# Query and key preparation in six units, with the hash rows written straight into the score stacks

**Profile.** The page is one execution under the profiler, slowest core; times in us unless marked ns, Lnnn a source line. Parts: engine busy times, 40 slices in busy tenths (PEclk is TensorE's granted clock), DMA queues, the critical chain, the costliest instruction groups (busy, mean ns, idle before and its releaser), DMA issues.

```text
span 929.8 us, 13504 instructions
## 1 busy us (share of the span) xinstructions
PE 889.1 (96%) x4998; PEld 775.9 (83%) x4998; DVE 394.9 (42%) x751; ACT 414.2 (45%) x698; POOL 307.9 (33%) x208
## 2 busy tenths in 40 slices
PE   7999999999998699999999999999999999999997
PEld 5667666666656689999999999999889899999996
DVE  6876776676855722222222222222333333333222
ACT  5767667667665034344343444422453323333222
POOL 3201100000610145685655656579753200100100
PEclk9999999999999799999999999999999999999999
DMA  6772473364303123757656544353532110000000
GB/s 162 176 175 62 116 176 83 94 153 103 101 31 114 37 83 113 249 166 223 193 183 201 173 155 162 117 175 113 185 124 68 45 34 23 34 0 1 35 0 35
DMA packets 69269, 103.98 MB, mean 112 GB/s; under 512 B 33268, under 2 KB 35316, under 8 KB 69204
## 3 DMA queue, kind: packets, MB, share of 16 engines
q1 hardware_dynamic: 54112, 72.75, 27.2%
q0 software_dynamic: 5488, 15.51, 5.3%
q10 hardware_dynamic: 9604, 14.88, 4.7%
HBM read 64.61 MB, written 20.81 MB: 92 GB/s over the span
## 4 chain that ended last, share of the span: by engine, by line
PE 86%; DVE 8%; issue 2%; ACT 2%; DMA 1%; POOL 1%; SPq 0%; ACTq 0%; DVEq 0%; POOLq 0%
PE psS L889 15%; PE psS L1041 15%; PE psS L1056 10%; PE psS L907 7%; PE psV L764 7%; PE psT L750 5%; PE psS L737 5%; PE psV L1056 5%; PE psV L907 4%; PE psM L907 4%; DVE W L1112 3%; PE psM L721 2%; PE psT L922 1%; ACT probT L1461 1%; PE psT L868 1%
## 5 line engine op out<-in xcount | busy, mean ns | idle before, releaser
L539 POOL TENSOR_TENSOR W<-staged,W 128x1024 fp32r<-128x1024 f32 x80 | 191.5, 2395 | 127.0 <-ACT W L1528 108.3
L889 PE MATMUL psS<-xT_hi,W 128*128 128x416 f32 x512 | 142.4, 359 | 1.1 <-DVE xT_lo L1315 1.1
L1041 PE MATMUL psS<-x2T_hi,W 128*128 (+1 forms) x512 | 132.6, 340 | 0.0
L1452 ACT ACTIVATE prob<-psS,exp_arg 128x768 f32<-128x768 f32 x96 | 95.4, 994 | 27.6 <-DVE exp_arg L1121 27.3
L1118 DVE TENSOR_REDUCE neg_max<-psS 128x1 f32<-128x768 f32 x96 | 91.5, 953 | 36.3 <-PE psS L737 35.5
L1321 DVE SCALAR_TENSOR_TENSOR hT_lo<-psS,hT_hi 128x416 fp32r<-128x416 f32 x64 | 37.9, 592 | 156.4 <-ACT hT_hi L1521 156.4
L1461 ACT ACTIVATE probT<-psT 128x768 f32<-128x768 f32 x96 | 77.9, 812 | 56.0 <-PE psT L750 54.4
L1041 PEld LDWEIGHTS psS<-x2T_hi,W 128*128 128x128 f32 x512 | 93.1, 188 | 5.2 <-POOL W L539 0.4
L534 POOL TENSOR_TENSOR W<-staged,ones_col 128x1024 fp32r<-128x1024 f32 x13 | 24.6, 1894 | 214.5 <-PE psS L737 132.5
L737 PE MATMUL psS<-W 128*128 128x384 f32 x384 | 91.2, 360 | 4.2 <-ACT prob L1452 3.4
L889 PEld LDWEIGHTS psS<-xT_hi,W 128*128 128x128 f32 x512 | 92.9, 189 | 2.3 <-issue 1.2
(11 more groups left out here) (258 smaller groups left out, 1406.5 us busy)
## 6 DMA issues: line engine op xcount, KB each, us to landing
staged<-in_moe_w SPq DMA_DIRECT2D x64, 512.0 KB, 3.6
ys_dram<-x_sb ACTq DMA_DIRECT2D x68, 208.0 KB
W<-q_hi SPq DMA_DIRECT2D x30, 192.0 KB, 3.4
W<-k_hi SPq DMA_DIRECT2D x30, 192.0 KB, 3.7
staged<-in_moe_w_in SPq DMA_DIRECT2D x8, 512.0 KB, 3.5
staged<-in_moe_w_out SPq DMA_DIRECT2D x8, 512.0 KB, 3.6
v_raw<-in_v SPq DMA_DIRECT2D x8, 384.0 KB, 4.5
x_dram<-x_sb SPq DMA_DIRECT2D x2, 1536.0 KB, 7.0
```

The costliest lines, as they stand in the source:

```text
L539: nc.gpsimd.tensor_tensor(W[:, at + BLOCK:at + BLOCK + CH], staged[:, n % 2], W[:, at:at + CH].bitcast(F32), ALU.subtract).then_inc(s_spli ...
L889: mm = nc.tensor.matmul(psS[:, 0, f % 2, 0:TM], W[:, at:at + P], x[:, t % 2, c], start=c == 0 and n == 0, stop=c == DC - 1 and n == 2)
L1041: mm = nc.tensor.matmul(psS[:, 0, f % 2, 0:GN], W[:, at:at + P], x[:, bass.ds(buf + c * GN, GN)], start=c == 0 and n == 0, stop=c == DC - ...
L1452: nc.scalar.activation(prob[:, o, :].rearrange("p (a c) -> p a c", a=2), psS[:, o, :, 0:HALF], ACT.Exp, bias=exp_arg[:, o, 0:1], scale=exp ...
```

**Starting point.**

- time, median of 3 runs: 931.55 us (930.76 to 932.51)
- profiled execution: time, span: 931.59 us, 929.8 us
- PE busy over the span: 889.1 us (96%)
- DVE, ACT, POOL busy: 394.9, 414.2, 307.9 us
- PE busy in 154.78 to 188.57 us, one pair of heads: 31.87 of 33.79 us
- DVE, ACT, POOL busy there: 23.57, 23.02, 0.00 us
- granted TensorE clock there: 1.00

**Computes.**

```python
q_bits = (np.einsum('bhsd,dk->bhsk', q, proj) > 0).astype(np.int64)
k_bits = (np.einsum('bhsd,dk->bhsk', k, proj) > 0).astype(np.int64)
q_bucket = np.sum(q_bits * powers, axis=-1)
k_bucket = np.sum(k_bits * powers, axis=-1)
mask = q_bucket[:, :, :, None] == k_bucket[:, :, None, :]
scores = scale * np.matmul(q, k.transpose(0, 1, 3, 2))
scores = np.where(mask, scores, -1000000000.0)
...
x = _moe_ref(x=x, **moe_kwargs)
return _moe2_ref(x=x, **moe2_kwargs)
```

**Change tried.** A pair is now prepared in six units: for q, then for k, two that turn a half and one that hashes both halves. ACT copies each turned half, unrounded, into a new tile `turned`. One hash unit multiplies `turned` in plain fp32 by a hash matrix of 64 columns, one matmul for each half, into the two halves of psM's partitions. GpSimd rounds `turned` into the high part and subtracts for the low part. DVE no longer writes low parts; it writes 12 mask rows a head and half ("planes") into the stacks, four pieces a side, and in its order they stand behind the statistics of the step. The first k unit waits until the four q planes are out of psM. In a steady pair the q planes come after the DVE statistics issued in the rounds of step 2 and step 3, two each; in the first pair all four come at step 3. GpSimd first builds the new matrices and zeroes the unused stack rows. The DMAs move wider pieces, and the loads of raw q and k are issued apart. The very first pair of heads is prepared as before.

```diff
+    UNIT_STEPS = {0: 0, 1: 1, 2: 2, 4: 3, 5: 4, 6: 5}
+    FIRST_STEPS = {1: 0, 2: 1, 3: 2, 4: 3, 5: 4, 6: 5}
+    PLANES = {2: (0, 1), 3: (2, 3), 6: (4,), 7: (5, 6), 8: (7,)}
+    FIRST_PLANES = {3: (0, 1, 2, 3), 6: (4,), 7: (5, 6), 8: (7,)}
...
@@ SyncE
                 for hi, lo, s, u in ((q_hi, q_lo, s_stq, 2), (k_hi, k_lo, s_stk, 4)):
-                    sp.wait_ge(s_ud, UNITS * pr + u)
+                    if pr:
+                        sp.wait_ge(s_qklo, 4 * (pr - 1) + u)
+                    else:
+                        sp.wait_ge(s_ud, u)
                     for hh in range(0 if pr else 1, 2):
                         rows, slot = slice(hh * D, (hh + 1) * D), 2 * (pr % 2) + hh
-                        moves = (((QA, 0, hi), (QA, 1, hi), (QB, 0, lo)), ((KA, 0, hi), (KA, 1, lo), (KB, 0, hi)))[u // 2 - 1]
-                        for which, at, src in moves:
-                            sp.dma_start(stack(slot, which)[at * D:(at + 1) * D].bitcast(F32), src[rows].bitcast(F32)).then_inc(s, 16)
+                        if u == 2:
+                            upper, lower, which = q_parts[rows].bitcast(F32), hi[rows].bitcast(F32), QA
+                        else:
+                            upper, lower, which = hi[rows, None, :].bitcast(F32).to_broadcast([D, 2, S]), lo[rows].bitcast(F32), KA
+                        sp.dma_start(stacks(slot, which)[0:D].bitcast(F32).rearrange("p (a n) -> p a n", a=2), upper).then_inc(s, 16)
+                        sp.dma_start(stack(slot, which)[D:P].bitcast(F32), lower).then_inc(s, 16)
...
@@ GpSimd
+            def round_half(pr, i):
+                c = slice(i % 2 * HALF, (i % 2 + 1) * HALF)
+                hi, lo = ((q_hi, q_lo), (k_hi, k_lo))[i // 2]
+                n = 4 * (pr - 1) + i + 1
+                pool.wait_ge(s_hi, 4 * pr + i + 1)
+                if i in (0, 2):
+                    pool.wait_ge((s_stq, s_stk)[i // 2], moved(pr))
+                nc.gpsimd.tensor_tensor(hi[:, c], turned[:, c], ones_col[:].to_broadcast([P, HALF]), ALU.mult).then_inc(s_qkhi, 1)
+                pool.wait_ge(s_qkhi, n)
+                nc.gpsimd.tensor_tensor(lo[:, c], turned[:, c], hi[:, c].bitcast(F32), ALU.subtract).then_inc(s_qklo, 1)
+
+            for pr in range(1, PAIRS):
+                for i in range(4):
+                    round_half(pr, i)
+                if pr <= 4:
+                    split_chunk(0, pr - 1)
...
@@ TensorE
+            def unit(pr, u):
+                side, part = divmod(u, 3)
+                if part == 0:
+                    pe.wait_ge((s_q, s_k)[side], 32 * (pr + 1))
+                    pe.wait_ge(s_ud, drained(pr, 4 * side))
+                else:
+                    pe.wait_ge(s_hi, 4 * pr + 2 * side + part)
+                if part < 2:
+                    raw = (q_raw, k_raw)[side]
+                    for j in range(NT // 2):
+                        last = nc.tensor.transpose(psM[:, j * P:(j + 1) * P],
+                                                   raw[:, part * (NT // 2) + j].rearrange("p h d -> p (h d)"), ident[:])
+                else:
+                    if pr == 1:
+                        pe.wait_ge(s_wide, 20)
+                    for half in range(2):
+                        last = nc.tensor.matmul(psM[half * D:(half + 1) * D, 0:HALF], hash_w[:, side],
+                                                turned[:, half * HALF:(half + 1) * HALF], start=True, stop=True)
+                last.then_inc(s_unit, 1)
...
@@ VectorE
+            def planes(pr, side, hh, half):
+                dve.wait_ge(s_unit, units_done(pr, 3 * side + 3))
...
+                rows = slice(half * D + hh * 32, half * D + hh * 32 + 2 * bits)
+                nc.vector.tensor_scalar(stack(2 * (pr % 2) + hh, (QB, KB)[side])[D:D + 2 * bits, half * HALF:(half + 1) * HALF],
+                                        psM[rows, 0:HALF], thr_w[rows, side:side + 1], thr_w[rows, 2 + side:3 + side],
+                                        ALU.is_gt, ALU.mult).then_inc(s_ud, 1)
...
-                if n:
-                    pr, u = unit_at(n - 1)
-                    if pr < PAIRS and 0 <= u < UNITS:
-                        unit(pr, u)
                 if n + 2 < STEPS:
                     statistics(n + 2)
+                if n:
+                    pr, at = (n - 1) // PS + 1, (n - 1) % PS
+                    if pr < PAIRS:
+                        for i in (FIRST_PLANES if pr == 1 else PLANES).get(at, ()):
+                            planes(pr, i // 4, i // 2 % 2, i % 2)
...
@@ ScalarE
+            def unit(pr, u):
+                side, half = divmod(u, 3)
+                act.wait_ge(s_unit, units_done(pr, u + 1))
+                at_least(act, s_qklo, 4 * (pr - 1) + 2 * (side - 1) + half + 1)
+                nc.scalar.activation(turned[:, half * HALF:(half + 1) * HALF], psM[:, 0:HALF], ACT.Copy,
+                                     scale=1.0 if side else SCALE).then_inc(s_hi, 1)
```

More of the change, by code:

```diff
@@ L28, in attention_moe_ffn @@
     UNITS = 8
+    LATER_UNITS = 6
+    UNIT_STEPS = {0: 0, 1: 1, 2: 2, 4: 3, 5: 4, 6: 5}
+    FIRST_STEPS = {1: 0, 2: 1, 3: 2, 4: 3, 5: 4, 6: 5}
+    PLANES = {2: (0, 1), 3: (2, 3), 6: (4,), 7: (5, 6), 8: (7,)}
+    FIRST_PLANES = {3: (0, 1, 2, 3), 6: (4,), 7: (5, 6), 8: (7,)}
     PS = 2 * NT
@@ L116, in attention_moe_ffn @@
             oT_head = tmp(c, "oT", [P, 2, HALF])
-            q_hi = tmp(c, "q_hi", [P, S], F32R)
-            q_lo = tmp(c, "q_lo", [P, S], F32R)
+            q_parts = tmp(c, "q_parts", [P, 2, S], F32R)
+            q_hi, q_lo = q_parts[:, 0], q_parts[:, 1]
             k_hi = tmp(c, "k_hi", [P, S], F32R)
@@ L127, in attention_moe_ffn @@
             thrQ, thrK, sclQ, sclK = (thr[:, i:i + 1] for i in range(4))
+            turned = tmp(c, "turned", [P, S])
+            hash_w = tmp(c, "hash_w", [P, 2, D])
+            thr_w = tmp(c, "thr_w", [P, 4])
             neg_max = tmp(c, "neg_max", [P, 2, 2])
@@ L221, in stack, with stacks @@
             return W[:, at:at + S]
+        def stacks(slot, which):
+            if slot < 2:
+                at = BLOCK // 2 + slot * BLOCK + which * S
+            else:
+                n = (slot - 2) * 4 + which
+                at = 2 * BLOCK + n * S if n < 6 else 2 * BLOCK + (n + 2 * NT) * S
+            return W[:, at:at + 2 * S]
         QA, QB, KA, KB = range(4)
@@ L230, in av_bank, with unit_bank, units_done, drained @@
             return psM if hd == HEADS - 1 else psV
-        def unit_bank(u, first):
-            return (psS[:, 0, 0], psS[:, 0, 1], psS[:, 1, 0], psS[:, 1, 1], psT[:, 0], psT[:, 1], psV, psM)[u] if first else psM
+        def unit_bank(u):
+            return (psS[:, 0, 0], psS[:, 0, 1], psS[:, 1, 0], psS[:, 1, 1], psT[:, 0], psT[:, 1], psV, psM)[u]
+        def units_done(pr, u):
+            return (UNITS + LATER_UNITS * (pr - 1) if pr else 0) + u
+        def drained(pr, u):
+            return (UNITS + 8 * (pr - 1) if pr else 0) + u
         def moved(pr):
-            return max(96 * pr - 48, 0)
+            return max(64 * pr - 32, 0)
         def columns(t, buf, j):
@@ L264, in attention_moe_ffn @@
         s_stq = sem("s_stq"); s_stk = sem("s_stk")
+        s_wide = sem("s_wide")
+        s_qkhi = sem("s_qkhi"); s_qklo = sem("s_qklo")
         s_ud = sem("s_ud")
@@ L391, in unit_at @@
         def unit_at(n):
-            return n // PS + 1, n % PS - (n < PS)
+            return n // PS + 1, (FIRST_STEPS if n < PS else UNIT_STEPS).get(n % PS, -1)
         def attention_over(eng):
-            eng.wait_ge(s_unit, UNITS * PAIRS)
+            eng.wait_ge(s_unit, units_done(PAIRS, 0))
             eng.wait_ge(s_hi, 4 * PAIRS)
-            eng.wait_ge(s_ud, UNITS * PAIRS)
+            eng.wait_ge(s_ud, drained(PAIRS, 0))
+            eng.wait_ge(s_qklo, 4 * (PAIRS - 1))
             eng.wait_ge(s_T, STEPS)
@@ L412, in _, with load_raw @@
         def _(sp):
[L413 to L419, removed]
+            def load_raw(pr, side):
+                raw, view, s = ((q_raw, q_v, s_q), (k_raw, k_v, s_k))[side]
+                sp.wait_ge(s_unit, units_done(pr - 1, (2, 4 if pr == 1 else 5)[side]))
+                for hh in range(2):
+                    sp.dma_start(raw[:, :, hh], view[2 * pr + hh].rearrange("p (t d) -> p t d", d=D)).then_inc(s, 16)
             def load_v(pr):
@@ L455, in _ @@
             sp.dma_start(k_raw[:, :, 0], k_v[0].rearrange("p (t d) -> p t d", d=D)).then_inc(s_k, 16)
-            load_qk(1)
+            load_raw(1, 0)
+            load_raw(1, 1)
             for pr in range(PAIRS):
@@ L460, in _ @@
                 for hi, lo, s, u in ((q_hi, q_lo, s_stq, 2), (k_hi, k_lo, s_stk, 4)):
-                    sp.wait_ge(s_ud, UNITS * pr + u)
+                    if pr:
+                        sp.wait_ge(s_qklo, 4 * (pr - 1) + u)
+                    else:
+                        sp.wait_ge(s_ud, u)
                     for hh in range(0 if pr else 1, 2):
```

(102 more changed lines are left out.)

**Outcome.** Run time went up by 1.2%.

The changed kernel took 943.34 us, the median of 4 runs (937.6 to 944.0), against 931.15 us before (930.41 to 932.51, 4 runs): ratio 1.0116, 95% interval 1.0074 to 1.0157. It is 12.2 us slower.

The account below looks back on a forecast made before the run. PE was taken to set attention's pace. Per pair, 4.2 us saved less 1.44 us of matmuls and a 1.9 us hold gave 0.9 us; six steady preparations gave 5.2 us, so 931.55 - 5.2 = 926.3 us, range 919 to 934 us.

Parts of the forecast that it names:

- one new hold: On PE at the first k unit, which must wait for the last two q planes behind fresh statistics: 1.9 us a pair.
- The first hold: PE's wait at the first k unit: 2.6 us of DVE work, 0.65 us covered by transposes, leaving 1.9 us.
- The gains: On PE, per pair: 4.2 us removed against 1.44 us of new hash matmuls and a 1.9 us hold, net 0.9 us.
- old holds: PE's hash weight loads held behind DVE's thresholds in the kernel before; their removal was to save 2.0 us a pair.
- The first pair: First preparation, four planes behind one statistics: 1.4 us more hold, offset by less DVE work on the path; taken as even.
- way to a slower kernel: Hold about twice as long, GpSimd delaying first pairs: 2 us more in seven preparations, 940 us; slower by over 0.2%: chance 0.16.
- The engines off the path: DVE's dropped low parts and GpSimd's added rounding were to lie off the path, since both engines have slack there.

**Why the prediction was wrong.**

**The outcome.** The kernel became 12.2 us slower (943.3 against 931.15 us) because DVE writes the planes behind the statistics of scores that PE has only just finished, and twice in a pair PE's next instruction needs such a plane. PE waited 16.2 us at the first k units and 9.3 us at the scores that open the next pair. With only the order of planes and statistics exchanged the kernel took 915.2 us, 28 us less, and both waits were gone from all steady pairs. So everything else in the change together is a gain of about 15 us against the kernel before.

**The step that failed.** The prediction allowed for "one new hold", the first k unit. It traced what waits for the q planes and not what waits for the k planes. The last k plane is put in the round of step 8, behind the statistics of step 11's scores; PE's next scores, of step 12, need it. That second hold was 9.3 us in all, 1.1 us in a steady pair. With the last plane one round earlier that wait was gone, and the kernel took 936.6 us, 6.8 us less, since some new waits came in its place. The code held all that was needed to see it: the table of planes, and a wait of the pair's first scores on the count of everything that DVE writes for the pair.

**The first hold** was right: 2.6 us of statistics and two planes less 0.65 us of transposes, 1.9 us, was expected, and 2.1 us was measured in a steady pair. With the q planes alone placed a round earlier, a steady pair fell by 2.0 us and the kernel to 924.5 us.

**The gains** were right as well. A steady pair should have lost 4.2 us of hash matmuls and old holds and gained 1.44 us of new matmuls. The new unit took 0.80 us where half of 1.44 was expected, 1.6 us a pair. 33.79 - 4.2 + 1.6 = 31.19 us, and with the planes put back ahead of the statistics the steady pair took 31.17 us.

**The first pair** was taken as even. Its k unit waited 3.5 us, behind four planes, and the clock fell there: the first normalisation of a head came at 53.67 us instead of 48.36, a loss of 5.3 us. The prediction's way to a slower kernel, a steady hold about twice as long and GpSimd's setup in the way of the first pairs, at 940 us, was not what happened, although the time is near: the steady hold was 2.1 us, the setup ended at 17.6 us, and PE's hash matmuls waited for nothing.

**The clock** was not in the sum. Four holds, one of 3.5, two of 2.1 and one of 2.6 us, were followed by stretches at 1.2 GHz, 17.0 us in all, where the kernel before had none in attention. Four other holds of 2.1 us were followed by none. With four unread matmuls (about 1.1 us) in each hold of the first k unit, the steady pair stayed the same, 3.4 us at that clock were left, and the kernel took 939.2 us, 4.1 us less; the last normalisation came 6.3 us earlier. The changed kernel as it is took 937.6 us in the one of its four runs that had a mean clock of 0.990, and 942.8 to 944.0 us in those with 0.983 to 0.985. So 4 to 6 of the 12 us are the clock's, and they vary from run to run. The Trainium skill, page "TensorE: Matmul & The Clock Gate", section "Part 1: The HAM clock gate", says that the throttled state is the default and activity releases it; the traces agree as far as they go, since ten and eight unread matmuls in the two holds of each preparation left no drop in attention, with no change to the real work.

**The engines off the path.** That the work moved to GpSimd lies off the path was right for this kernel, with little to spare: with the planes ahead of the statistics, and so no holds, and GpSimd's subtraction done twice, the kernel went from 915.2 to 927.3 us, as PE waited for the DMA that carries k's low part. In the changed kernel the same doubling cost 3.6 us; how that splits between the clock, longer holds and DVE was not settled.

**The sum.** Forecast was a gain of 5.2 us, measured a loss of 12.2, 17.4 us apart. The second hold (9.3), the clock (4 to 6) and the first pair's wait (3.5) make 17 to 19. The three overlap in part, since one drop lies in the first pair, and some time came back behind attention, where the changed kernel ran 2.8 us shorter than the kernel before (from the last normalisation to the end of the span 643.9 against 646.7 us); what that was is not shown.

**What to carry to other kernels.**

When work is put behind a fresh operation in an engine's order, list for every piece its first reader on the bottleneck engine, not only for the piece that frees a buffer: a piece that is read in the next step has to stand ahead of whatever waits for that engine's latest output. DVE was busy 41% of the whole span and 22.99 us of a pair's 34.44, and it held up the chain by order alone. And where the bottleneck engine is TensorE, price an idle hold above its length, since the clock may fall behind it.

**What the runs showed of the hardware.**

A hold can cost more than itself: 3.4 us at 1.2 GHz followed two of the six holds of 2.1 us and one of 2.6 us, and 6.8 us followed the one of 3.5 us, in pairs in which PE was otherwise nearly always busy. With about 1.1 us of unread matmuls inside the holds of the first k unit, none of the six was followed by a stretch any more. The hold of 2.6 us, left as it was, was not either, so a single trace doesn't say which hold will be followed by one.

GpSimd work lengthens a small DVE operation. In the changed kernel exp_arg took 356 ns on average, before 267 ns. Three lines of the changed kernel's timeline:

```profile
241.54 1.00 POOL L618 TENSOR_TENSOR k_lo<-turned,k_hi 128x384 fp32r<-128x384 f32 x1
241.78 0.77 DVE L1224 SCALAR_TENSOR_TENSOR exp_arg<-neg_max 128x2 f32<-128x2 f32 x1
...
249.35 0.16 DVE L1224 SCALAR_TENSOR_TENSOR exp_arg<-neg_max 128x2 f32<-128x2 f32 x1
```

The one that began while GpSimd subtracted ended with it, at 242.55 us; the other took 0.16 us. The Trainium skill, page "SBUF — State Buffer", section "SBUF: two separate sides", says that a DVE operation with two SBUF inputs and a GpSimd operation that reads SBUF exclude each other for the whole instruction; this agrees. The large statistics operation, which reads PSUM, kept its length (953 and 956 ns).

Two fp32 matmuls of 384 columns, one for each half of the output partitions, took 0.80 us together. A unit of the kernel before, three matmuls of 384 columns in the rounded format, took 0.55 us, and the new unit does the work of two of them.
